# Attention with the scores formed a second time, transposed, in place of transposes of the weights

## The chip, the cores and the metric

One Trainium2 chip, one core of it. The metric is the device time of one execution in microseconds. The kernel before took 1352.43 us (median of 3 runs, 1346.89 to 1353.38).

## The reference

Three layers follow each other. Only the first is touched by the change.

```python
# q, k, v: (4, 8, 576, 64): 32 heads of 576 positions with 64 components
scores = (1 / sqrt(64)) * q @ k.T
scores = where(i // 64 >= j // 64, scores, -1e9)       # causal in blocks of 64
attn = exp(scores - max(scores, axis=-1))
attn = attn / (sum(attn, axis=-1) + 1e-9)
x = (attn @ v) reshaped to 2304 tokens x 512
x = softplus(x @ w_in) @ w_out                          # 512 -> 2048 -> 512
out = top-2 mixture of 8 experts of x                   # 512 -> 1024 -> 512 each
```

## The kernel before

All engines run programs of their own and meet at semaphores. The program has three stages: the attention over 32 heads, the dense layer in 6 groups of 384 tokens, and the experts. All of the change is in the attention.

A head's 576 positions make five items of queries (four of 128, one of 64); item i needs the first 128(i+1) keys (576 in the last). q and k come from memory transposed and are kept twice, as a rounded part and a remainder, because TensorE's fp32r format drops low bits.

For an item TensorE forms the scores (`score`: one matmul with `k_hi`, one with `k_lo`, both against `q_st`, whose 128 rows hold q rounded and its remainder, and a small bf16 one that adds the mask), VectorE takes the row maximum from PSUM (`row_max`), ScalarE takes the exponential with the maximum as bias and the row sums beside it (`exp`), TensorE transposes the weights in blocks of 128 (`transpose_probs`), ScalarE copies these to SBUF (`take_pT`), TensorE multiplies them with v (`weigh`), and VectorE scales the result by one over the row sum (`divisor`, `reciprocal`, `take_o`). After each two heads the result is transposed into `xT` (`transpose_x`, `take_xT`). These steps are written out as a software pipeline over ten items (two heads), and a loop repeats it 16 times.

The order of the transfers is SyncE's program (`load_pair`, L302 to L316). For each head it waits until the raw q and k of an earlier head have been split (`s_split_lo`), issues four transfers of q and k into the raw buffer (two buffers), in every second head a chunk of the dense layer's weights (`load_chunk`), and then, once the head before last in the same v buffer is done (`s_o`), two transfers of v (`load_v`; two buffers). `scale_q` on ScalarE, `split_hi` on VectorE and `split_lo` on GpSimd do the splitting, two heads ahead of the head that `weigh` is at.

TensorE's `weigh` waits for its head's v (`s_v`) before the first matmul of a head.

Of the kernel before, what the change touches and what calls it, by code (L numbers as in the profile page):

```python
# [21 lines left out]
ALU = mybir.AluOpType  # L22
ACT = mybir.ActivationFunctionType
X = mybir.AxisListType.X
ds = bass.ds

P = 128
# [3 lines left out]
PAIR = 2 * QT  # L31
PAIRS = HEADS // 2
XT_FIRST = 3
# [42 lines left out]
def build(nc, qT, kT, v, w_all, w_gate, w_noise, noise, out, x_sorted, y_packed):  # L76
    ctx = ExitStack()
    with ctx:
# [8 lines left out]
        mask_rows = sb("mask_rows", [P, P], BF16)  # L87
        mask_cols = sb("mask_cols", [P, DH], BF16)
# [18 lines left out]
        with ExitStack() as tmp:  # L107
            sb("hold", [P, 2 * WCOLS], FP32, tmp)
            q_raw = sb("q_raw", [P, 2, SEQ], FP32, tmp)
            k_raw = sb("k_raw", [P, 2, SEQ], FP32, tmp)  # L110
            q_st = sb("q_st", [P, 2, QT * P], FP32R, tmp)
            k_hi = sb("k_hi", [P, 2, SEQ], FP32R, tmp)
            k_lo = sb("k_lo", [P, 2, SEQ], FP32R, tmp)
            v_sb = sb("v_sb", [P, 2, QT, DH], FP32, tmp)
            probs = sb("probs", [P, QT, QT * P], FP32, tmp)
            probsT = sb("probsT", [P, QT, 4 * P], FP32, tmp)
            x_nat = sb("x_nat", [P, QT, P], FP32, tmp)
            neg_max = sb("neg_max", [P, QT], FP32, tmp)
            row_sum = sb("row_sum", [P, QT], FP32, tmp)
            den = sb("den", [P, QT], FP32, tmp)  # L120
            inv = sb("inv", [P, QT], FP32, tmp)
        W = sb("W", [P, 2, 2, WCOLS], FP32R)


        with ExitStack() as tmp:
# [40 lines left out]
        ps0123 = ctx.enter_context(nc.psum_tensor("ps0123", [P, 2048], FP32))  # L166
        ps01, ps23 = ps0123[:, 0:1024], ps0123[:, 1024:2048]
        ps4, ps5, ps6, ps7 = (ctx.enter_context(nc.psum_tensor(f"ps{n}", [P, 512], FP32)) for n in (4, 5, 6, 7))


        score_bank = [0, 1, 2, 3, 0, 2, 3, 0, 1, 2]
        scores = [ps0123[:, 512 * n:min(512 * n + 1024, 2048)] for n in score_bank]
        pT, o_ps, xT_ps = [ps4, ps5], ps6, ps7
# [8 lines left out]
        s_small = sem("s_small")  # L182
        s_loaded = [sem("s_loaded0"), sem("s_loaded1")]
        s_v = [sem("s_v0"), sem("s_v1")]
        s_scaled = sem("s_scaled")
        s_q_hi = sem("s_q_hi")
        s_k_hi = sem("s_k_hi")
        s_split_lo = sem("s_split_lo")
        s_scores = sem("s_scores")
        s_max = sem("s_max")  # L190
        s_exp = sem("s_exp")
        s_pT = sem("s_pT")
        s_pT_sb = sem("s_pT_sb")
        s_den = sem("s_den")
        s_inv = sem("s_inv")
        s_o = sem("s_o")
# [59 lines left out]

        def attention_pairs(eng, body):


            with eng.Fori(0, BATCH - 1) as b:  # L260
                with eng.Fori(0, HPB // 2) as p:
                    body(b * HPB + p * 2, b, p, False)
            b = BATCH - 1
            with eng.Fori(0, HPB // 2 - 1) as p:
                body(b * HPB + p * 2, b, p, False)
            body(b * HPB + HPB - 2, b, HPB // 2 - 1, True)
# [5 lines left out]
        def _(sp):  # L272
            def load_qk(h, s):
                for half in (0, DH):
                    sp.dma_start(q_raw[half:half + DH, s, :], qT[ds(h, 1), :, :].rearrange("a d s -> (a d) s"))\
                      .then_inc(s_loaded[s], 16)
                    sp.dma_start(k_raw[half:half + DH, s, :], kT[ds(h, 1), :, :].rearrange("a d s -> (a d) s"))\
                      .then_inc(s_loaded[s], 16)

            def load_v(h, s):  # L280
                sp.dma_start(v_sb[:, s, 0:4, :],
                             v[ds(h, 1), 0:4 * P, :].rearrange("a (t p) d -> p (a t) d", p=P)).then_inc(s_v[s], 16)
                sp.dma_start(v_sb[0:SEQ - 4 * P, s, 4, :],
                             v[ds(h, 1), 4 * P:SEQ, :].rearrange("a s d -> (a s) d")).then_inc(s_v[s], 16)
# [7 lines left out]
            wait(sp, s_zero, 4)  # L292
# [6 lines left out]
            for s in range(2):  # L299
                sp.wait_ge(s_split_lo, 2 * s + 2)  # L300
                load_qk(2 + s, s)

            def load_pair(it, last):

                for s in range(2):
                    if not last:
                        sp.wait_ge(s_split_lo, it * 4 + (2 * s + 6))
                        apart(sp)
                        load_qk(it * 2 + (4 + s), s)
                    if s == 1:  # L310
                        sp.wait_ge(s_w, it + 1)
                        apart(sp)
                        load_chunk(it + 1, 0)
                    sp.wait_ge(s_o, it * (2 * QT) + (QT * s + QT))
                    apart(sp)
                    load_v(it * 2 + (2 + s), s)  # L316

            with sp.Fori(0, PAIRS - 2) as it:
                load_pair(it, False)

                sp.dma_start(y_packed[ds(it * (2 * P) + ZERO_T * P, 2 * P), :].rearrange("(t p) n -> p t n", p=P),
                             x2T[:, :, :].rearrange("p k n -> p (k n)")[:, None, :].to_broadcast([P, 2, DM]))\
                  .then_inc(s_yzero, 16)
            load_pair(PAIRS - 2, True)

            sp.wait_ge(s_w, CPW)
# [11 lines left out]
        def _(pool):  # L338

            pool.memset(ident[:, :], 0.0).then_inc(s_const, 1)  # L340
            pool.memset(before[:, :], 1.0).then_inc(s_const, 1)
            pool.memset(ones[:, :], 1.0).then_inc(s_const, 1)
            pool.memset(mask_rows[:, :], 0.0).then_inc(s_const, 1)
            pool.memset(mask_cols[:, :], 0.0).then_inc(s_const, 1)
# [6 lines left out]
            pool.wait_ge(s_const, 8)  # L351
# [5 lines left out]
            pool.wait_ge(s_const, 10)  # L357
            pool.memset(mask_rows[0:1, 0:DH], 1.0).then_inc(s_const, 1)
            pool.memset(mask_cols[0:1, :], -8.0e9).then_inc(s_const, 1)
            pool.wait_ge(s_const, 12)  # L360

            def split_lo(h, s):

                pool.wait_ge(s_k_hi, h + 1)
                pool.tensor_tensor(k_lo[:, s, :], k_raw[:, s, :], k_hi[:, s, :].bitcast(FP32),
                                   ALU.subtract).then_inc(s_split_lo, 1)

                pool.wait_ge(s_split_lo, 2 * h + 1)
                pool.wait_ge(s_q_hi, h + 1)
                pool.tensor_tensor(q_st[DH:P, s, 0:SEQ], q_raw[DH:P, s, :], q_st[DH:P, s, 0:SEQ].bitcast(FP32),  # L370
                                   ALU.subtract).then_inc(s_split_lo, 1)
                pool.wait_ge(s_split_lo, 2 * h + 2)
# [15 lines left out]
            split_lo(0, 0)  # L388
            split_lo(1, 1)
            wait(pool, s_zero, 4)  # L390
            pool.dma_start(x_sorted[NE * CAP:ROWS, :],
                           zeros[:, :, :].rearrange("p k n -> p (k n)")).then_inc(s_xzero, 16)
            with pool.Fori(0, PAIRS - 1) as it:
                split_lo(it * 2 + 2, 0)
                split_chunk(it, 0, it + 1, 0, it * CH)
                split_lo(it * 2 + 3, 1)
            split_chunk(PAIRS - 1, 0, PAIRS, 0, (PAIRS - 1) * CH)

            def split_set(n, buf, free=None, lo=0, hi=CPW):


                for c in range(lo, hi):
                    if free:
                        free(c)
                    loads = (n - 1) * (CPW // 2) + (CPW + c // 2 + 1 if c % 2 == 0 else c // 2 + 1)
                    split_chunk(n * CPW + c, c % 2, loads, buf, c * CH)
# [10 lines left out]
            pool.wait_ge(s_xT_sb, 2 * PAIRS + 1)  # L417
# [46 lines left out]
        def _(act):  # L464
            for s in (s_y_sb, s_stored):
                act.sem_inc(s, FIRST)
            def exp(m, j):
                i, w, q = j % QT, item_w[j % QT], item_q[j % QT]
                act.wait_ge(s_max, m + 1)
                if not isinstance(m, int):  # L470
                    act.wait_ge(s_pT, m - 2)
                act.activation(probs[0:q, j % QT, 0:w], scores[j % PAIR][0:q, 0:w], ACT.Exp,
                               bias=neg_max[0:q, j % QT:j % QT + 1], scale=1.0,
                               accum_out=row_sum[0:q, j % QT:j % QT + 1]).then_inc(s_exp, 1)

            def take_pT(m, j):
                n = (j % QT + 1) * item_q[j % QT]
                act.wait_ge(s_pT, m + 1)
                wait(act, s_o, m - 1)
                act.activation(probsT[:, j % QT, 0:n], pT[j % 2][:, 0:n], ACT.Copy).then_inc(s_pT_sb, 1)  # L480

            def scale_q(h, s):

                act.wait_ge(s_loaded[s], h * 32 + (64 - 32 * s))
                act.activation(q_raw[:, s, :], q_raw[:, s, :], ACT.Copy, scale=0.125).then_inc(s_scaled, 1)
                wait(act, s_scores, QT * (h - 1))
# [695 lines left out]
```

## Time and profile before

| | |
|---|---|
| median of the runs | 1352.43 us |
| span of the profiled execution, first to last instruction | 1345.3 us |
| from the span to the median (start and end of an execution lie in it) | 7.1 us |
| attention, up to the last copy into xT | 279.6 us |
| one pair of heads in the loop | 16.5 us |
| TensorE, share of the span busy | 90% |

The profile has no total of its own for the profiled execution beside its span; 1345.3 us and the runs' 1346.89 to 1353.38 us bound what lies around it. A matmul's duration in the rows runs from its start to the modelled end, and neighbours overlap; what one costs in a stream is the distance from one start to the next.

### The profile page before, as it was taken

What the parts mean: (1) busy time and instruction counts of PE and PEld (TensorE: products, weight loads), DVE (VectorE), ACT (ScalarE), POOL (GpSimd) and SP (SyncE); (2) the same over time, 40 slices, a digit from 0 to 9 for tenths busy, and PEclk for the clock granted to TensorE, in tenths of its full rate; (3) what the DMA queues carried; (4) which work ended last, traced back from release to release, by engine and by line L of the source; (5) the groups of instructions that cost most, each with busy time, mean ns of one, the idle gap of its engine ahead of it and who ended that gap; (6) DMA issues with size and microseconds to landing.
All of it is one profiled execution on the core that took longest, in us unless ns stands there. A gap on an engine that the chain in (4) does not pass through costs nothing.

```text
span 1345.3 us, 25137 instructions
## 1 busy us (share of the span) xinstructions
PE 1210.0 (90%) x6838; PEld 1045.7 (78%) x6839; DVE 507.8 (38%) x1413; ACT 516.7 (38%) x1146; POOL 479.4 (36%) x482
## 2 busy tenths in 40 slices
PE   6999999989999999999993699929999999999980
PEld 5878888879999999998882588728788888888860
DVE  4666666664444444444554211101111111111133
ACT  5777777743434353434330122202222322232220
POOL 4444444453010010101463763677770005302205
PEclk9999999989999999999996799969999999999995
DMA  5444444322000010101132543344541113212418
GB/s 135 140 135 139 136 138 139 113 63 63 1 24 24 6 41 0 47 0 47 55 109 94 155 143 109 109 125 133 142 147 47 47 39 116 79 47 93 131 35 281
DMA packets 81401, 121.82 MB, mean 91 GB/s; under 512 B 30624, under 2 KB 30624, under 8 KB 81376
## 3 DMA queue, kind: packets, MB, share of 16 engines
q1 hardware_dynamic: 59920, 73.01, 19.1%
q10 hardware_dynamic: 14976, 27.27, 6.0%
q0 software_dynamic: 6480, 21.24, 4.7%
q8 instruction: 12, 0.20, 0.1%
q14 instruction: 13, 0.11, 0.0%
HBM read 86.61 MB, written 34.87 MB: 90 GB/s over the span
## 4 chain that ended last, share of the span: by engine, by line
PE 76%; DMA 6%; issue 6%; POOL 5%; ACT 3%; DVE 2%; SPq 0%; ACTq 0%; POOLq 0%; DVEq 0%
PE ps L1096 5%; PE ps L1098 5%; PE ps L1004 5%; PE ps L1097 5%; PE ps L1120 5%; PE ps L1122 5%; PE ps L1121 5%; PE ps L1020 5%; PE ps L1021 5%; PE ps L1006 5%; PE ps L1005 5%; PE ps L1019 5%; PE ps L957 5%; DMA stage<-w_all 4%; PE ps L1106 2%
## 5 line engine op out<-in xcount | busy, mean ns | idle before, releaser
L870 DVE TENSOR_TENSOR hT_lo<-ps,hT_hi 128x512 fp32r<-128x512 f32 x84 | 54.1, 687 | 465.4 <-ACT hT_hi L583 465.4
L385 POOL TENSOR_TENSOR W<-stage,W 128x512 fp32r<-128x512 f32 (+1 forms) x160 | 207.1, 1295 | 14.9 <-POOL W L383 2.8
L381 POOL TENSOR_SCALAR W<-stage 128x512 fp32r<-128x512 f32 x145 | 90.7, 626 | 259.1 <-PE ps L1122 135.2
L1096 PE MATMUL ps<-W,xs_hi 128*128 x336 | 138.5, 412 | 30.5 <-POOL W L385 30.5
L413 POOL DMA_INDIRECT x_sorted<-x,rows_of x36 | 37.0, 1027 | 298.6 <-DVE rows_of L769 289.5
L520 ACT ACTIVATE h_abs<-ps 128x384 f32<-128x384 f32 x96 | 47.2, 492 | 234.7 <-PE ps L1006 229.1
L1004 PE MATMUL ps<-x_hi,W 128*128 128x384 f32 x384 | 132.9, 346 | 3.9 <-DVE x_lo L704 3.9
L1098 PE MATMUL ps<-W,xs_lo 128*128 x336 | 135.0, 402 | 0.0
L1097 PE MATMUL ps<-W,xs_hi 128*128 x336 | 134.4, 400 | 0.0
L1120 PE MATMUL ps<-W,hT_hi 128*128 x336 | 130.9, 389 | 2.1 <-DVE hT_lo L870 2.1
L1122 PE MATMUL ps<-W,hT_lo 128*128 x336 | 130.7, 389 | 0.0
L1121 PE MATMUL ps<-W,hT_hi 128*128 x336 | 130.7, 389 | 0.0
L1006 PE MATMUL ps<-x_hi,W 128*128 128x384 f32 x384 | 130.2, 339 | 0.0
L1005 PE MATMUL ps<-x_lo,W 128*128 128x384 f32 x384 | 130.0, 339 | 0.0
L711 DVE SCALAR_TENSOR_TENSOR g_sb<-ps,h_abs 128x384 f32<-128x384 f32 x96 | 53.6, 558 | 200.6 <-ACT h_abs L524 199.3
L957 PE MATMUL ps<-v_sb,probsT 128*128 128x64 f32 (+1 forms) x960 | 116.0, 257 | 5.6 <-ACT probsT L480 5.2
L957 PEld LDWEIGHTS ps<-v_sb,probsT 128*128 128x128 f32 (+1 forms) x960 | 102.5, 173 | 15.7 <-issue 6.8
L1021 PE MATMUL ps<-W,g_lo 128*128 128x512 f32 x288 | 113.8, 395 | 0.0
L1020 PE MATMUL ps<-W,g_hi 128*128 128x512 f32 x288 | 113.5, 394 | 0.0
L1019 PE MATMUL ps<-W,g_hi 128*128 128x512 f32 x288 | 112.1, 389 | 0.1
L588 ACT ACTIVATE y_sb<-ps 128x512 f32<-128x512 f32 x42 | 25.1, 598 | 204.9 <-PE ps L1122 204.9
L1096 PEld LDWEIGHTS ps<-W,xs_hi 128*128 128x128 f32 x336 | 65.2, 194 | 44.9 <-issue 32.5
(150 smaller groups left out, 2378.0 us busy)
## 6 DMA issues: line engine op xcount, KB each, us to landing
stage<-w_all SPq DMA_DIRECT2D x160, 256.0 KB, 2.6
xs<-x_sorted ACTq DMA_DIRECT2D x44, 256.0 KB, 2.7
y_packed<-y_sb ACTq DMA_DIRECT2D x42, 256.0 KB, 2.1
q_raw<-qT SPq DMA_DIRECT2D x64, 144.0 KB, 2.9
k_raw<-kT SPq DMA_DIRECT2D x64, 144.0 KB, 3.0
y_packed<-x2T SPq DMA_DIRECT2D x14, 512.0 KB, 3.0
out<-y_high ACTq DMA_DIRECT2D x18, 256.0 KB, 4.9
v_sb<-v SPq DMA_DIRECT2D x32, 128.0 KB, 2.5
```

What stands on the lines that cost most here:

```text
L385: pool.tensor_tensor(W[:, buf, 1, ds(col, CH)], stage[:, slot, :], hi.bitcast(FP32), ALU.subtract).then_inc(s_w, 1)
L957: last = mm(o_ps[0:q, 0:DH], probsT[:, j % QT, b * q:(b + 1) * q], v_sb[:, s, b, :], start=b == 0, stop=b == i)
L1004: mm(h_ps[f % 2], w_hi, x_hi[:, k, :], start=k == 0, stop=False)
L1005: mm(h_ps[f % 2], w_hi, x_lo[:, k, :], start=False, stop=False)
L1006: last = mm(h_ps[f % 2], w_lo, x_hi[:, k, :], start=False, stop=k == KD - 1)
L1021: last = mm(acc[j], g_lo[:, f % RING, t], W[:, 1, 0, c], start=False, stop=f == FC - 1)
L1096: mm(o, x_h, w_hi, start=k == 0, stop=False)
L1097: mm(o, x_h, w_lo, start=False, stop=False)
L1098: last = mm(o, x_l, w_hi, start=False, stop=k == KD - 1)
L1120: mm(ey_ps[:, :], h_h, w_hi, start=f == 0, stop=False)
L1121: mm(ey_ps[:, :], h_h, w_lo, start=False, stop=False)
L1122: last = mm(ey_ps[:, :], h_l, w_hi, start=False, stop=f == EF - 1)
```

## The change

The scores of a head are formed twice. The first time they are as before in rows of queries, for the row maxima alone, with the items in the order 4, 3, 2, 1, 0. The second time they are formed transposed, keys in rows, three groups for each head, and the exponential of these is already what `weigh` needs, so that the transposes of the weights and their copies go. In the transposed form the row maximum lies along the columns and can't be a bias: the five columns of negated maxima, split into rounded part and remainder, are transposed by TensorE (`transpose_max`), spread by VectorE over ten rows of `q_two` (`shift`), and enter the scores as further contraction rows against ones in `k_two`. The mask enters in the same way through five rows. v has a column of ones, so that `weigh` gives the row sums as its 65th column, and VectorE normalizes a whole head at once (`norm`). ScalarE rounds q a second time into `q_two` (`round_q_again`) and takes over the copies into `xT`.

The loop over pairs is gone: all 32 heads are written out, in steps r in which TensorE works on the row scores of head r+2, the transposed scores of head r+1 and the weighing of head r. q and k have four slots for their split parts, the raw q and k two as before, v two as before.

```diff
 # SyncE
-            def load_pair(it, last):
-                for s in range(2):
-                    if not last:
-                        sp.wait_ge(s_split_lo, it * 4 + (2 * s + 6))
-                        load_qk(it * 2 + (4 + s), s)
-                    if s == 1:
-                        sp.wait_ge(s_w, it + 1)
-                        load_chunk(it + 1, 0)
-                    sp.wait_ge(s_o, it * (2 * QT) + (QT * s + QT))
-                    load_v(it * 2 + (2 + s), s)
+            for h in range(HEADS):
+                if h + 2 < HEADS:
+                    sp.wait_ge(s_round, 3 * h + 3)
+                    sp.wait_ge(s_low_part, 2 * h + 2)
+                    load_qk(h + 2, h % 2)
+                if h % 2 == 1 and h >= 3:
+                    wait(sp, s_w, h // 2 - 1)
+                    load_chunk(h // 2, h // 2 % 2)
+                if h >= 4:
+                    sp.wait_ge(s_o, h - 3)
+                    load_v(h - 2, h % 2)
...
 # ScalarE
+            def round_q_again(h):
+                act.activation(q_two[0:DH, h % SLOTS, 0:SEQ], q_raw[0:DH, h % 2, :], ACT.Copy).then_inc(s_round, 1)
+            def exp(h, g):
+                act.wait_ge(s_colT, 3 * h + g + 1)
+                if g == 0:
+                    wait(act, s_o, h - 1)
+                    act.activation(probsT[:, h % 2, 0:SEQ].rearrange("p (a n) -> p a n", a=2), colT_ps[0], ACT.Exp,
+                                   scale=0.125).then_inc(s_exp, 1)
...
+            for r in range(-1, HEADS + 2):
+                if r + 3 < HEADS:
+                    round_k(r + 3)
+                    round_q(r + 3)
+                if r + 1 < HEADS:
+                    exp(r + 1, 0)
+                if r >= 2:
+                    take_xT(r)
+                if r + 3 < HEADS:
+                    round_q_again(r + 3)
+                if r + 1 < HEADS:
+                    exp(r + 1, 1)
+                    exp(r + 1, 2)
...
 # TensorE
+            def weigh(h, i):
+                q = item_q[i]
+                if i == 0:
+                    pe.wait_ge(s_v[h % 2], 32 * (h // 2 + 1))
+                    wait(pe, s_o_sb, h)
+                pe.wait_ge(s_exp, 3 * h + (1, 2, 3, 3, 3)[i])
+                for t in range(i + 1):
+                    at = PT_AT[t] + (i - t) * P
+                    last = mm(o_ps[0:q, i, :], probsT[:, h % 2, at:at + q], v_sb[:, h % 2, t, :],
+                              start=t == 0, stop=t == i)
...
+            def column_scores(h, g):
+                s = h % SLOTS
+                wait(pe, s_exp, 3 * h + (0, 0, 1)[g])
+                if g == 0:
+                    parts = [(colT_ps[0][:, a, :], 0, slice(a * HALF, a * HALF + HALF)) for a in range(2)]
+                elif g == 1:
+                    parts = [(colT_ps[1][:, 0:448], 1, slice(P, SEQ)), (colT_ps[1][:, 448:512], 4, slice(4 * P, SEQ))]
+                else:
+                    parts = [(colT_ps[2][:, 0:320], 2, slice(2 * P, SEQ)), (colT_ps[2][:, 320:512], 3, slice(3 * P, SEQ))]
+                for o, t, q in parts:
+                    k = slice(t * P, t * P + P)
+                    mm(o, k_one[:, s, k], q_one[:, s, q], start=True, stop=False)
+                    if g == 0:
+                        pe.wait_ge(s_shift, h + 1)
+                    last = mm(o, k_two[0:K_COL, s, k], q_two[0:K_COL, s, q], start=False, stop=True)
+                last.then_inc(s_colT, 1)
```

Where the instructions stand now is shown at three places, all around the loading of one v. The first is SyncE before: the second half of the loop's body, for one head, with the semaphores that its rows wait for.

```order
L275 ISA [waits s_split_lo]
L275 DMA q_raw<-qT 64x576
L277 DMA k_raw<-kT 64x576
L275 DMA q_raw<-qT 64x576
L277 DMA k_raw<-kT 64x576
L311 REGISTER_ALU
L287 ISA [waits s_w]
L287 DMA stage<-w_all 128x512
L314 REGISTER_ALU
L281 ISA [waits s_o]
L281 DMA v_sb<-v 128x4x64
L283 ISA
```

The same on SyncE now, for h = 5, which loads q and k of head 7, a chunk, and v of head 3.

```order
L276 DMA q_raw<-qT 64x576 [waits s_low_part,s_round]
L278 DMA k_raw<-kT 64x576
L276 DMA q_raw<-qT 64x576
L278 DMA k_raw<-kT 64x576
L288 DMA stage<-w_all 128x512 [waits s_w]
L282 DMA v_sb<-v 128x4x64 [waits s_o]
L284 DMA v_sb<-v 64x64
```

The order of the issues is as before, but the first wait is now for three roundings of head 5 (`s_round`) and for its remainders (`s_low_part`), and the v behind it belongs to head 3, where it belonged to the same head as the split parts before.

The three roundings are ScalarE's. Its rows in step r = 2 are these (k and q of head 5 rounded, first exponential of head 3, copy into xT, the second rounding of head 5's q, the other exponentials of head 3).

```order
L477 ACTIVATE k_one<-k_raw 128x576 [waits s_colT,s_loaded1]
L480 ACTIVATE q_one<-q_raw 128x576
L489 ACTIVATE probsT<-ps 128x576 [waits s_o,s_colT]
L501 ACTIVATE xT<-ps 128x512 [waits s_xT]
L483 ACTIVATE q_two<-q_raw 64x576
L493 ACTIVATE probsT<-ps 128x512 [waits s_colT] x2
```

The last rounding of head 5 stands behind the first exponential of head 3 and behind the copy into xT.

On TensorE step r = 3 starts as follows: maxima of head 4, row scores of head 5, the first matmul of weighing head 3 (the row that waits for v), and what stands behind it up to the transposed scores of head 4.

```order
L955 MATMUL ps<-ident,max_cols 106x128 [waits s_xT_sb,s_max_cols]
L948 MATMUL ps<-k_one,q_one 128x288 [waits s_max,s_round,s_low_part]
L949 MATMUL ps<-k_two,q_two 128x288
L948 MATMUL ps<-k_one,q_one 128x288
L949 MATMUL ps<-k_two,q_two 128x288
L983 MATMUL ps<-v_sb,probsT 128x66 [waits s_exp,s_o_sb,s_v1]
L948 MATMUL ps<-k_one,q_one 128x512 [waits s_max]
L949 MATMUL ps<-k_two,q_two 128x512
L983 MATMUL ps<-v_sb,probsT 128x66 [waits s_exp]
L983 MATMUL ps<-v_sb,probsT 128x66
L948 MATMUL ps<-k_one,q_one 128x384 [waits s_max]
L949 MATMUL ps<-k_two,q_two 128x384
```

The wait for v stands ahead of all further work of the step: the row scores of three further items, the rest of the weighing, and the transposed scores of head 4, whose exponential is ScalarE's row L489 of the same step.

## Rows read from the trace of the kernel before

**Rows 1.** The page: the span, then the granted clock in 40 slices.
```profile
span 1345.3 us, 25137 instructions
...
PEclk9999999989999999999996799969999999999995
```

**Rows 2.** Busy time by stretch: PE, PEld, DVE, ACT, POOL; then clock, DMA share, GB/s.
```profile
100.00:200.00 100.00, 93.68 (x768) 80.62 (x767) 68.78 (x267) 72.34 (x204) 45.05 (x36) 1.00 0.47 136
```

**Rows 3.** SyncE's DMA issues in time: start us, us, line, tile.
```profile
30.09 0.47 SPq L275 DMA_DIRECT2D q_raw<-qT  x1
...
31.93 0.55 SPq L277 DMA_DIRECT2D k_raw<-kT  x1
...
33.51 0.37 SPq L281 DMA_DIRECT2D v_sb<-v  x1
34.08 0.48 SPq L283 DMA_DIRECT2D v_sb<-v  x1
...
46.62 0.47 SPq L275 DMA_DIRECT2D q_raw<-qT  x1
```

**Rows 4.** DMA issues of the attention, 30 to 270: KB, median us to landing.
```profile
k_raw<-kT SPq DMA_DIRECT2D x54, 144.0 KB, 2.9
...
v_sb<-v SPq DMA_DIRECT2D x29, 128.0 KB, 2.5
v_sb<-v SPq DMA_DIRECT2D x29, 16.0 KB, 2.3
```

**Rows 5.** Tile v_sb, 30 to 275: spread of its landing.
```profile
DMA to landing us min/median/max: 2.0/2.5/3.0
```

**Rows 6.** ACT groups by shape, 30 to 290: count, busy us, mean ns.
```profile
L472 ACT ACTIVATE probs<-ps,neg_max 64x576 f32<-64x576 f32 x30 | 21.7, 725 | 0.0
...
L485 ACT ACTIVATE q_raw<-q_raw 128x576 f32<-128x576 f32 x28 | 18.9, 676 | 0.0
...
L480 ACT ACTIVATE probsT<-ps 128x512 f32<-128x512 f32 x30 | 17.4, 582 | 0.0
...
L480 ACT ACTIVATE probsT<-ps 128x128 f32<-128x128 f32 x30 | 8.3, 278 | 22.6 <-PE ps L946 22.6
```

**Rows 7.** Timeline of one head: start us, us, engine, operation, count.
```profile
98.57 0.38 ACT L480 ACTIVATE probsT<-ps 128x256 f32<-128x256 f32 x1 [0.91 <-PE ps L946]
...
99.18 0.41 PE L957 MATMUL ps<-v_sb,probsT 128*128 128x64 f32 x2 [0.31 <-ACT probsT L480]
...
101.13 0.42 PEld L946 LDWEIGHTS ps<-ident,probs 128*128 128x128 f32 x4
...
103.58 0.97 PEld L957 LDWEIGHTS ps<-v_sb,probsT 128*128 128x128 f32 x8
...
105.26 0.66 PEld L957 LDWEIGHTS ps<-v_sb,probsT 128*64 128x64 f32 x10 [0.21 <-issue]
```

**Rows 8.** Two neighbouring 512-column matmuls of the expert stage, full clock.
```profile
757.17 0.40 PE L1096 MATMUL ps<-W,xs_hi 128*128 x1
757.40 0.39 PE L1097 MATMUL ps<-W,xs_hi 128*128 x1
```

**Rows 9.** Stretches around pauses of TensorE, columns as in rows 2.
```profile
279.00:282.40 3.40, 0.00 (x0) 0.00 (x0) 2.23 (x3) 2.76 (x4) 2.62 (x3) 0.95 0.00 0
282.40:288.80 6.40, 5.98 (x17) 5.10 (x18) 3.71 (x3) 1.71 (x4) 5.86 (x6) 0.50 0.33 92
902.10:905.70 3.60, 0.02 (x1) 0.03 (x1) 1.65 (x3) 1.30 (x3) 2.93 (x3) 1.00 0.61 201
906.90:910.00 3.10, 3.10 (x8) 2.40 (x8) 0.00 (x0) 0.00 (x0) 2.93 (x4) 0.50 0.34 89
910.50:913.50 3.00, 3.00 (x15) 2.47 (x14) 0.00 (x0) 0.41 (x1) 1.95 (x4) 1.00 0.44 122
1301.00:1302.90 1.90, 0.00 (x0) 0.00 (x0) 0.98 (x2) 1.08 (x2) 0.00 (x0) 1.00 0.36 138
```

**Rows 10.** Tile xT: ns min/median/max, first and last start.
```profile
L672 DVE COPY xT<-ps x32: 495/680/855, 30.6 to 279.1; 128x384 f32 x15, 128x192 f32 x15, 128x384 f32<-128x384 f32 x1, 128x192 f32<-128x192 f32 x1
```

More of the change, by code:

```diff
@@ L466, in _ @@
                 act.sem_inc(s, FIRST)
[L467 to L474, printed above, removed]
@@ L489, in pair @@
-            def pair(h0, b, p, last):
-                m0 = h0 * QT
-                for j in range(PAIR):
-                    if not last and j in (1, 6):
-                        scale_q(h0 + (2 + j // QT), j // QT)
-                    if not last or j + 3 < PAIR:
-                        exp(m0 + (j + 3), j + 3)
-                    if not last or j + 2 < PAIR:
-                        take_pT(m0 + (j + 2), j + 2)
-            act.preload_act_table_set("natural_log_exp_and_others")
-            scale_q(0, 0)
@@ new lines, in norm @@
+            def norm(h):
+                dve.wait_ge(s_o, h + 1)
+                dve.reciprocal(inv[:, :], o_ps[:, :, DH]).then_inc(s_inv, 1)
+                dve.wait_ge(s_inv, h + 1)
+                at = h % 2 * DH
+                dve.tensor_tensor(x_nat[:, h // 2 % 2, :, at:at + DH], o_ps[:, :, 0:DH],
+                                  inv[:, :, None].to_broadcast([P, QT, DH]), ALU.mult).then_inc(s_o_sb, 1)
+            dve.wait_ge(s_aux_sb, 4)
+            dve.wait_ge(s_aux, 5)
+            for r in range(-2, HEADS + 1):
+                if r >= 1:
+                    norm(r - 1)
+                if r + 2 < HEADS:
+                    row_max(r + 2, 0)
+                if 0 <= r + 1 < HEADS:
+                    shift(r + 1)
+                if r + 2 < HEADS:
+                    for n in range(1, QT):
+                        row_max(r + 2, n)
+                    columns(r + 2)
@@ L961, in transpose_x, with score @@
-            def transpose_x(h0, part):
-                pe.wait_ge(s_o_sb, h0 * QT + (QT + XT_FIRST + 1 if part == 0 else PAIR + 1))
-                apart(pe)
-                pe.wait_ge(s_xT_sb, h0 + (1 + part))
-                apart(pe)
-                at = 0
-                for i in (range(XT_FIRST), range(XT_FIRST, QT))[part]:
+            def score(h, n):
+                i, s = ITEMS[n], h % SLOTS
+                if n == 0:
+                    wait(pe, s_aux_sb, 4 if h == 1 else 0)
+                    pe.wait_ge(s_low_part, 2 * h + 2)
+                    pe.wait_ge(s_round, 3 * h + 3)
+                wait(pe, s_max, QT * h + (-1, 0, 1, 1, 2)[n])
+                q = slice(i * P, i * P + P)
+                if i == QT - 1:
+                    parts = [(score_ps[i][:, a, :], slice(a * HALF, a * HALF + HALF)) for a in range(2)]
+                else:
+                    parts = [(score_ps[i][:, 0:item_w[i]], slice(0, item_w[i]))]
+                for o, k in parts:
+                    mm(o, q_one[:, s, q], k_one[:, s, k], start=True, stop=False)
+                    last = mm(o, q_two[0:K_ROW, s, q], k_two[0:K_ROW, s, k], start=False, stop=True)
+                last.then_inc(s_scores, 1)
@@ L969, in transpose_x @@
+            def transpose_x(r):
+                part, pair = r % 2, (r - 2) // 2
+                wait(pe, s_o_sb, 2 * pair + 2)
+                wait(pe, s_shift, min(r + 2, HEADS))
+                wait(pe, s_xT_sb, r - 2)
+                for n, i in enumerate((range(4), (4,))[part]):
                     q = item_q[i]
-                    last = pe.transpose(xT_ps[:, at:at + q], x_nat[0:q, i, :], ident[0:q, 0:q])
-                    at += q
+                    last = pe.transpose(xT_ps[:, n * P:n * P + q], x_nat[0:q, pair % 2, i, :], ident[0:q, 0:q])
@@ L972, in transpose_x @@
                 last.then_inc(s_xT, 1)
-            def pair(h0, b, p, last):
-                m0 = h0 * QT
-                for j in range(PAIR):
-                    weigh(m0 + j, j, h0)
-                    if not last or j + 4 < PAIR:
-                        score(m0 + (j + 4), j + 4, h0 + (j + 4) // QT)
-                    if not last or j + 2 < PAIR:
-                        transpose_probs(m0 + (j + 2), j + 2)
-                    if j >= PAIR - 2:
-                        transpose_x(h0, j - (PAIR - 2))
```

400 lines of the change are left out of this document (198 added, 202 removed).

## The prediction

> **What bounds the kernel now.** I read the page first: the span is 1345.3 us, and the attention at its left end runs with the granted clock at full (the nines of the first slices, [rows 1]). The copies into xT bound that stage: the first is at 30.6 us, the last starts at 279.1 and ends at 279.6 [rows 10]. Everything after it, 1345.3 - 279.6 = 1065.7 us, is not touched, and I carry it over as it is.
>
> The second view is the busy time by stretch: in 100 us of the attention TensorE shows 93.7, ScalarE 72.3, VectorE 68.8, GpSimd 45.1 [rows 2]. TensorE's number flatters it, since a matmul's modelled end reaches past the start of the next. By distances between starts, a head costs it: 15 transposes at no more than 0.42/4 = 0.105, at most 1.6 us; weighing 10 x 0.97/8 + 5 x 0.66/10 = 1.5 us [rows 7]; row scores 2 x (0.12 + 0.12 + 0.17 + 0.23 + 0.35) and four masks, 2.5 us (a 512-column matmul is 0.23 after its predecessor [rows 8]; smaller ones scaled, none under the 0.12 of a weighing matmul); with the transposes into xT about 6 us. The loop takes (46.62 - 30.09)/2 = 8.27 us a head [rows 3]. So TensorE is the largest engine, and a quarter of a head is waiting between engines. SyncE issues v at 33.51 and 34.08, close behind q and k [rows 3], and it has landed 2.0 to 3.0 us later [rows 5]; that v is for a head which `weigh` reaches a head later, so nobody waits for it.
>
> **The change by its engines.** Of these sums none becomes the bound:
> - TensorE loses 15 transposes and four mask matmuls (about 2 us), keeps the weighing at 1.5 (66 columns for 64, still less than its weight loads), and gains the second scores: 4 x 0.13 + 2 x 0.20 + 2 x 0.14 + 4 x 0.12 = 1.7 us, one transpose more for the maxima. The sum is 1.8 + 1.7 + 1.5 + 0.4 = 5.4 us a head.
> - ScalarE loses five copies of transposed weights and the reading of the row sums, and has three exponentials (0.73 + 2 x 0.69, from 0.725 for 576 columns), three roundings of 0.68 and a copy into xT (0.58 for 512 columns, 0.28 for the small part, taken from the copies of 512 and 128 columns) [rows 6]: 4.6 us.
> - VectorE keeps its maxima and has few small instructions left, so less than the 68.8 x 0.0827 = 5.7 us a head of now; GpSimd keeps its two subtractions a head and a chunk every second one, 45.1 x 0.0827 = 3.7 us [rows 2].
>
> With some 0.3 us of waiting that is 5.7 us a head, 2.6 less than now, if nothing else ends last.
>
> **What ends last: v.** The SyncE rows of the new order decide. v of head r is issued behind q and k of head r+4, and these wait for the second rounding of head r+2. That rounding is in ScalarE's step r-1, behind the first exponential of head r, which needs the transposed scores of head r, which TensorE forms in step r-1 behind the first `weigh` of head r-1, which waited for v of head r-1. So each v hangs on the v before it, by a chain that goes through all of one step:
> - TensorE from the first matmul of `weigh` to the end of the first transposed scores: 2 x 0.23 (512 columns), 2 x 0.17 (384), 6 weighing matmuls x 0.12, 4 x 0.13 (288): 2.06 us [rows 7, 8].
> - Hand-off to ScalarE 0.23 (I take for each hand-off what rows 7 show from a copy's end at 98.95 to the matmul at 99.18).
> - ScalarE: exponential 0.73, copy into xT 0.43 on average, rounding 0.68 [rows 6]: 1.84. Nothing in between waits: the maxima and the ten rows of `shift` are done while TensorE stands.
> - Hand-off to SyncE 0.23; four issues at (31.93 - 30.09)/3 = 0.61: 2.45; the chunk in every second head, half of 0.7: 0.35; from the first to the second v issue 34.08 - 33.51 = 0.57 [rows 3].
> - Landing of the second v, 2.3 [rows 4], and hand-off to TensorE 0.23.
>
> Sum: 2.06 + 0.23 + 1.84 + 0.23 + 2.45 + 0.35 + 0.57 + 2.3 + 0.23 = 10.26 us a step. Buffers don't come into it: the v slot has been free for a head, and the remainders of a head, for which SyncE waits too, GpSimd can start on after ScalarE's first rounding, early in the step, with less than 3.7 us of work. The bounds: landing 2.0 to 3.0 [rows 5], copies into xT up to the 0.86 that VectorE's longest took [rows 10], which gives 9.9 to 10.9 (below nothing no term can go, since each is work that has to be done in turn). TensorE has 5.4 us of work in 10.26 and stands for nearly 5 us at each `weigh`.
>
> **The clock in these pauses.** This is the second term. In the trace, TensorE paused from 279.0 to 282.4 and the clock fell just before the end (mean 0.95); the next 6.4 us ran at 0.50, 1.2 GHz, and only then 2.4 GHz came back. After a pause from 902.1 to 905.7 the stretch 906.9 to 910.0 was at 0.50 and 910.5 to 913.5 at 1.00 again. A pause of 1.9 us at 1301.0 changed nothing [rows 9]. A pause of 5 us is longer than both that cost the clock, so I expect it to fall in nearly every step and to come back as late after the work starts again as in the two cases, 4.8 and 6.4 us. At 0.50 there were 8 matmuls of 512 columns in 3.1 us, at 1.00 15 in 3.0: 1.9 times as long each. The 2.06 us of the chain lie at the front of the work, so they become 3.9, and the step 12.1 us; what TensorE does behind the chain hides in the pause.
>
> The Trainium skill has the same thing as a rule (TensorE: Matmul & The Clock Gate, section "HAM oscillation — how this bites in real kernels"): where a burst of matmuls is shorter than the wait for the transfer behind it, the clock is throttled again in each round and every burst starts cold. It speaks against this change, and by it the steps are the 12.1 us above; without it they are 10.26. The rows on the three pauses agree with it, with the 1.9 us pause as the limit on its reach.
>
> **The sum.** The first two heads have their v from the start and are done at about 31 us, as now (first copy 30.6 us; the new constants cost VectorE and GpSimd some us at the start beside the loads, which I leave in the range, 0 to 4 us). Heads 2 to 27 hang on the chain: 26 x 12.1 = 315 us. The last four find v issued without q and k before it and go at 5.7: 23 us. The attention ends at 31 + 315 + 23 = 369 us against 279.6, 89 us later. Transition and dense layer as before: the pause and the slow 6 us behind it are there in both. The span is 1345.3 + 89 = 1434; with the 7 us by which the median of the runs stands above the span (1352.4), 1441 us.
>
> **Rivals.**
> - The chain with the clock kept up, or falling only in a few steps. For it: the 1.9 us pause changed nothing. Against it: both pauses over 3 us cost the clock [rows 9]. 26 x 10.26 + 54 (31 and 23 from the sum) = 321 us, 41 later: 1393 us; half the steps slow, 1417.
> - v is not late, and the kernel is faster: if the order on SyncE leaves v time, or a step overlaps in a way I miss, TensorE decides with 5.7 us a head: 31 + 30 x 5.7 = 202 us, 78 earlier, 1275 us. For it: TensorE, ScalarE and VectorE all lose work. Its condition is that v's transfers start some 5 us sooner relative to `weigh`; from a step of 8.7 us downward (26 x 8.7 + 54 = 280) it would be a gain. Against it: each link of the chain is a wait in the order or a place behind other work on one engine, and it has 10 us without the clock.
> - No change: a step of 8.4 to 8.9 us, at least 1.3 under the sum. Issues of 0.55 and landings of 2.0 give 9.7; I see no place for the rest.
>
> **How the numbers follow.** Chain with falling clock 0.60, chain with the clock up or partly so 0.24, v in time 0.12, no change 0.04. The predicted time is that of the first, 1441 us. The range takes in the first two with their bounds: below, 26 x 10.0 + 54, 34 us later, 1386; above, 12.1 + 0.6 in the chain and 4 us at the start, 1461, and a little for a clock that comes back later: 1465. Outside are the faster case and the ends, under 2 in 10. A measurement of this kernel can tell about 0.5% (7 us) from no change. Slower by more than that 0.84, within 0.03, faster 0.13.
>
> **What would show it.** In the profile after: the largest wait of TensorE is the first `weigh` matmul of a head for the transfer of v, about 5 us in each of 26 heads; starts of `weigh` 12 us apart, then four heads under 7; granted clock at 0.5 to 0.8 in the attention's slices, and 512-column matmuls 0.4 apart behind the pause; SyncE waiting for ScalarE's rounding, not for GpSimd, and 0.6 us between its issues; ScalarE and VectorE under half busy; the part from the last copy into xT to the end as long as now, 1066 us. Wrong is the first step if TensorE waits elsewhere or the heads are under 8 us apart; wrong is only the clock if they are 10 apart with the clock at 1.00.

## The result and the profile after

The changed kernel took 1512.46 us (median of 4 runs, 1501.46 to 1519.35) beside 1351.28 us for the kernel before on the same chip: 1.1185 times as long, 95% interval 1.1146 to 1.1224. The direction was as predicted, the size was not: 161 us where 89 were expected, and the time lies above the range.

First the page of the changed kernel, the span and the granted clock in 40 slices, beside [rows 1].

```profile
span 1499.8 us, 21817 instructions
...
PEclk9555767566569999999999958997999999999995
```

The span is cut in slices of 37.5 us. The row stands at 9 in the first slice; in the next eleven, up to 450 us, it stands at 5 to 7, so that the clock is at 1.2 GHz for most of the time; behind them it looks as before. The tile xT gives the end of the attention, as in [rows 10] (ns min/median/max, first and last start):

```profile
L501 ACT ACTIVATE xT<-ps x32: 279/676/1096, 47.1 to 432.0; 128x512 f32<-128x512 f32 x16, 128x64 f32<-128x64 f32 x16
```

With the 0.3 us of its last copy the attention ends at 432.3 us, 152.7 later than before, and the rest is 1499.8 - 432.3 = 1067.5 us against 1065.7. All of the loss lies in the attention. Its stretches, with the columns of [rows 2]:

```profile
42.80:152.00 109.20, 105.24 (x460) 97.61 (x460) 36.01 (x80) 32.41 (x56) 28.56 (x23) 0.50 0.29 84
...
152.60:162.60 10.00, 6.01 (x51) 5.57 (x50) 4.38 (x10) 4.32 (x7) 4.59 (x4) 0.98 0.37 100
163.00:176.00 13.00, 13.00 (x58) 12.03 (x58) 2.99 (x8) 3.66 (x7) 1.19 (x1) 0.50 0.34 98
350.00:432.00 82.00, 73.75 (x345) 68.19 (x344) 22.22 (x51) 21.28 (x36) 14.07 (x12) 0.54 0.15 39
432.00:1500.00 1068.00, 958.27 (x4806) 828.72 (x4806) 324.90 (x705) 321.74 (x601) 357.23 (x368) 0.95 0.26 80
```

This is the picture that the prediction did not have. From 42.8 to 152 us the clock is at 0.50 although TensorE shows 96% busy, and not in idle rounds of 5 us: it works nearly without a gap, slowly (four waits for v of 0.85 to 1.25 us lie in it). The row from 163 to 176 holds one head at 1.2 GHz: 13.0 us of work in 13.0 us. The waits from 40 to 440 us (total, times, longest) say how often v was late:

```profile
PE ps L983 <- DMA v_sb<-v: 46.1, 15, 4.8
...
SPq L276 <- ACT q_two L483: 156.9, 25, 8.6
```

TensorE's first `weigh` matmul (L983) waited for v 15 times and 46 us in all, where 26 waits of about 5 us were expected; SyncE's largest wait is ScalarE's second rounding (L483), as expected. Ten of the 15 waits took 2.9 to 4.8 us, and at each of these ten the clock fell; the other five took 0.6 to 1.25 us. Behind the ten it came back at very different times from the start of the work: once after 110 us, four times after 12.6 to 14.5, four times after about 19, and behind the last not until the attention's end. Most of that time no pause explains it, as these two stretches show:

```profile
262.80:281.70 18.90, 18.90 (x81) 17.72 (x81) 5.82 (x12) 4.25 (x8) 4.71 (x4) 0.50 0.23 68
372.70:421.30 48.60, 48.12 (x213) 44.88 (x213) 12.96 (x29) 11.84 (x20) 6.57 (x6) 0.50 0.08 23
```

One turn of the chain stands whole in the timeline (start us, us, engine, operation, count, idle before and its releaser), with rows between left out:

```profile
200.83 0.44 PE L983 MATMUL ps<-v_sb,probsT 128*128 128x66 f32 x2 [0.56 <-DMA v_sb<-v]
...
203.64 0.60 PE L996 MATMUL ps<-ident,x_nat 128*128 128x128 f32 x4
203.84 0.65 ACT L489 ACTIVATE probsT<-ps 128x576 f32<-128x576 f32 x1 [4.19 <-PE ps L972]
...
205.25 0.68 ACT L483 ACTIVATE q_two<-q_raw 64x576 fp32r<-64x576 f32 x1
...
205.96 0.47 SPq L276 DMA_DIRECT2D q_raw<-qT  x1
...
208.39 0.59 SPq L288 DMA_DIRECT2D stage<-w_all  x1
209.02 0.43 SPq L282 DMA_DIRECT2D v_sb<-v  x1
...
209.50 0.52 SPq L284 DMA_DIRECT2D v_sb<-v  x1
...
212.68 0.69 PE L983 MATMUL ps<-v_sb,probsT 128*128 128x66 f32 x2 [4.42 <-DMA v_sb<-v]
...
217.99 0.37 PE L996 MATMUL ps<-ident,x_nat 64*128 64x64 f32 x1
218.10 0.65 ACT L489 ACTIVATE probsT<-ps 128x576 f32<-128x576 f32 x1 [9.58 <-PE ps L972]
```

Every link of the predicted chain is there, from one late v to the next, 11.85 us apart with the clock up for TensorE's part: 2.81 on TensorE (200.83 to 203.64), 0.20 of hand-off, 2.09 on ScalarE, 3.57 to the second v issue (with a chunk), 3.18 to the matmul. Behind the pause of 4.42 us the clock is at 0.50 (until 227.1 us), and the same work of TensorE takes 212.68 to 217.99, 5.31 us. The first exponentials of heads 3 to 29 start from 46.25 to 391.02 us: 13.26 us a step.

### The profile page after: what moved, and what is told of

Same layout as the page of the kernel before. It is cut to its first block, busy times and chain, and to the rows that moved or that the text cites. A ratio compares the mean times of both kernels' runs of the same rounds, so it can differ in the third digit from the quotient of the medians.

```text
span 1499.8 us, 21817 instructions
## 1 busy us (share of the span) xinstructions
PE 1328.8 (89%) x6647; PEld 1171.0 (78%) x6648; DVE 478.4 (32%) x1038; ACT 452.6 (30%) x826; POOL 484.7 (32%) x486
## 4 chain that ended last, share of the span: by engine, by line
PE 76%; DMA 9%; POOL 5%; SPq 3%; ACT 2%; issue 2%; DVE 1%; POOLq 0%; ACTq 0%; DVEq 0%
PE ps L983 8%; PE ps L1044 4%; PE ps L1060 4%; PE ps L1061 4%; PE ps L1136 4%; PE ps L1046 4%; PE ps L1045 4%; PE ps L1059 4%; PE ps L1138 4%; PE ps L1137 4%; PE ps L1160 4%; PE ps L1162 4%; PE ps L1161 4%; DMA stage<-w_all 4%; PE ps L948 3%; DMA v_sb<-v 3%
## 5 line engine op out<-in xcount | busy, mean ns | idle before, releaser
L983 PEld LDWEIGHTS ps<-v_sb,probsT 128*128 128x128 f32 (+1 forms) x960 | 171.1, 262 | 62.1 <-DMA v_sb<-v 50.1
L983 PE MATMUL ps<-v_sb,probsT 128*128 128x66 f32 (+1 forms) x960 | 176.3, 347 | 47.5 <-DMA v_sb<-v 46.1
L390 POOL TENSOR_TENSOR W<-stage,W 128x512 fp32r<-128x512 f32 x160 | 207.2, 1295 | 13.3
L386 POOL TENSOR_SCALAR W<-stage 128x512 fp32r<-128x512 f32 x160 | 100.4, 628 | 288.4 <-PE ps L1162 131.8
L370 POOL TENSOR_TENSOR k_two<-k_raw,k_one 64x576 fp32r<-64x576 f32 x32 | 44.9, 1402 | 257.2 <-ACT k_one L477 257.0
L671 DVE TENSOR_REDUCE neg_max<-ps 128x1 f32<-128x512 f32 (+3 forms) x128 | 62.0, 491 | 199.4 <-PE ps L949 198.8
```

The lines of the kernel that those rows point to most:

```text
L390: pool.tensor_tensor(W[:, buf, 1, ds(col, CH)], stage[:, slot, :], hi.bitcast(FP32), ALU.subtract).then_inc(s_w, 1)
L983: last = mm(o_ps[0:q, i, :], probsT[:, h % 2, at:at + q], v_sb[:, h % 2, t, :], start=t == 0, stop=t == i)
```

## The experiments

The theory is that v is late through its place in SyncE's order, that this makes TensorE pause, and that the clock, which falls in the pauses or just behind them, does the rest. The rivals: the new work itself (small fp32 matmuls, second scores) takes 10 us and more a head or can't be run at 2.4 GHz whatever v does; and, once it was clear that v counts, that the clock's part is small.

### e1_v_first: v issued before q and k

```diff
 for h in range(HEADS):
+    if h >= 4:
+        sp.wait_ge(s_o, h - 3)
+        load_v(h - 2, h % 2)
     if h + 2 < HEADS:
         sp.wait_ge(s_round, 3 * h + 3)
...
-    if h >= 4:
-        sp.wait_ge(s_o, h - 3)
-        load_v(h - 2, h % 2)
```

> The only change against the changed kernel: SyncE issues v of head h-2 ahead of its wait for the roundings of head h, not behind it and behind four transfers of q and k. Theory A (the late v makes TensorE pause, the pause costs the clock, and at half clock TensorE's own work of a step, some 13 us, is the bound and the clock stays down): no wait for v, granted clock 1.00 in the attention from about the third head on, a step of 6.5 to 7.5 us (a full-clock step of the changed kernel has 7.4 us of TensorE's stream), attention done at 245 to 275 us, 1310 to 1350 us in all. Rival B (the clock is down because of the kind of matmuls in the new attention, whatever the pauses): still 0.5 to 0.7, steps near 13 us, 1480 to 1510 us. Rival C (something else in the chain, the remainders or the exponentials, sets the pace): clock up, steps near 10 us, about 1390 us.

Measured: 1335.34 us (median of 8 runs), 0.9909 times the kernel before, interval 0.9879 to 0.9938. That is 177 us less than the changed kernel, and about 1% less than the kernel before. The granted clock of its page, then its stretch of 200 us in the middle of the attention:

```profile
PEclk9999999989999999999995899969999999999995
```

```profile
60.00:260.00 200.00, 197.34 (x1545) 181.10 (x1544) 119.59 (x267) 103.06 (x184) 96.93 (x78) 1.00 0.50 139
```

No wait for v is left, the clock is at 1.00 in this stretch, and the first exponentials of two following heads show the step:

```profile
66.77 0.65 ACT L489 ACTIVATE probsT<-ps 128x576 f32<-128x576 f32 x1 [2.79 <-PE ps L972]
74.24 0.65 ACT L489 ACTIVATE probsT<-ps 128x576 f32<-128x576 f32 x1 [2.79 <-PE ps L972]
```

It is 7.47 us here. The order of one pair of transfers accounts for all of the loss, 1512 to 1335 us, and the first rival falls: the same matmuls take 7.5 us a head and ran at 2.4 GHz through these 200 us, in which nothing interrupted them.

### e2_v_late_once: one late v

The kernel of e1, but v of head 6 alone is issued in the old place.

```diff
-    if h >= 4:
+    if h >= 4 and h not in (8,):
...
+    if h in (8,):
+        sp.wait_ge(s_o, h - 3)
+        load_v(h - 2, h % 2)
```

> As e1, but for one head (head 6) v is issued as late as in the changed kernel. Theory A with the clock kept down by the work itself: one pause of 3 to 5 us at head 6, after which the clock stays at 0.50 for tens of us without any further wait for v, steps of 12 to 13 us meanwhile; 40 to 160 us over e1. Rival D (the clock comes back 5 to 6.5 us after the work starts again, as forecast): one step longer by the pause and some 4 us, 5 to 12 us over e1.

Measured: 1345.23 us (10 runs), ratio 0.9983, interval 0.9965 to 1.0000. The one wait, and the clock behind it (`weigh` is L986 in this kernel):

```profile
81.19 0.44 PE L986 MATMUL ps<-v_sb,probsT 128*128 128x66 f32 x2 [2.70 <-DMA v_sb<-v]
```

```profile
83.20:86.00 2.80, 2.80 (x14) 2.78 (x14) 0.35 (x1) 0.69 (x2) 0.04 (x1) 0.50 0.00 0
86.60:96.00 9.40, 9.33 (x74) 8.51 (x72) 5.08 (x13) 4.95 (x10) 2.82 (x2) 1.00 0.42 111
```

One late v costs a pause of 2.70 us and about 3 us at 1.2 GHz, then the clock is back, 5.2 us after the work started again. The last copy into xT starts 5 us later than in e1 (275.2 against 270.2 us); the medians lie 10 us apart. Here the short return held that the prediction had taken from [rows 9]. So the long stretch of the changed kernel needed another explanation than "one pause and it stays down".

### e3_fill: the pause filled with other matmuls

The changed kernel's order, with work of no use ahead of each `weigh` (it writes PSUM columns that nobody reads).

```diff
+FILL = 48
...
+    if c and r >= 2:
+        pe.wait_ge(s_o_sb, r)
+        for n in range(FILL):
+            mm(ps6[:, 384:512], ones[:, :], before[:, :], start=True, stop=True)
```

> The changed kernel with v as late as it is, and 48 small bf16 matmuls of constants (into unused PSUM columns) ahead of each weighing of heads 2 to 31, so that TensorE is not idle in the wait for v. Theory A: the clock stays at 1.00 in most of the attention; the chain of one v to the next is then what sets the step, 10.5 to 11.5 us with TensorE's part at full clock; attention done at 345 to 380 us, 1415 to 1455 us. Rival E (the clock is not what makes it slow, only the chain): no faster than the changed kernel, 1500 to 1580 us, since the small matmuls come on top. If the clock does fall, they cost 5 us a step more and it is slower than the changed kernel.

Measured: 1478.28 us, ratio 1.0980, interval 1.0954 to 1.1006. Its wait for v, and its copies into xT:

```profile
PE ps L984 <- DMA v_sb<-v: 26.6, 16, 2.7
```

```profile
L502 ACT ACTIVATE xT<-ps x32: 276/675/1092, 49.8 to 394.7; 128x512 f32<-128x512 f32 x16, 128x64 f32<-128x64 f32 x16
```

The value lies between the two expectations. More work for TensorE, and 34 us less time: the clock matters. But the attention still ends at 395 us: the chain stays, with steps of 10 to 11.9 us where the clock was up. The 34 us are a lower bound for the clock's part of the loss, since the clock still fell in places, and since in the heads without a wait for v the added matmuls, 2.7 us at 2.4 GHz, may themselves have set the step.

### e4_round_early: the chain made shorter

The second rounding of q moves ahead of the first exponential and the copy into xT on ScalarE.

```diff
     round_q(r + 3)
+    round_q_again(r + 3)
 if r + 1 < HEADS:
     exp(r + 1, 0)
 if r >= 2:
     take_xT(r)
-if r + 3 < HEADS:
-    round_q_again(r + 3)
```

> The changed kernel with ScalarE's second rounding of q moved ahead of the first exponential, so that SyncE's wait does not go through the exponential any more, but through GpSimd's remainders: v then lands some 10 us after ScalarE's step starts, whatever TensorE does. Theory A: with one early pause over 2 us the clock falls and stays down; then a step is TensorE's 12 to 13 us at half clock with hardly any wait for v, and the time stays within 3% of the changed kernel, 1470 to 1512 us. If no pause is long enough, steps of 9 us at full clock, about 1380 us. Rival E (only the chain): steps shorter by the 1.8 us that leave the chain, about 1460 us with the pauses still at each second head.

Measured: 1378.54 and 1386.00 us in two runs, 1406.12 and 1410.59 in two others. Theory A's 1470 to 1512 us and rival E's 1460 both missed; "no pause is long enough", 1380, came nearest, though the clock did fall in it. The attention of the profiled execution (1386.00) ends at 315 us. Three of its 17 waits for v, 18.6 us in all (`weigh` is L982 here), and the stretches behind the first and the last of them:

```profile
103.22 0.44 PE L982 MATMUL ps<-v_sb,probsT 128*128 128x66 f32 x2 [1.24 <-DMA v_sb<-v]
...
139.80 0.44 PE L982 MATMUL ps<-v_sb,probsT 128*128 128x66 f32 x2 [0.86 <-DMA v_sb<-v]
...
192.69 0.44 PE L982 MATMUL ps<-v_sb,probsT 128*128 128x66 f32 x2 [1.92 <-DMA v_sb<-v]
```

```profile
104.90:115.00 10.10, 10.10 (x48) 9.33 (x47) 2.31 (x8) 3.73 (x7) 1.17 (x1) 0.50 0.43 127
193.90:230.90 37.00, 37.00 (x166) 34.67 (x166) 11.89 (x28) 12.03 (x21) 8.44 (x7) 0.50 0.33 96
```

With the rounding out of it the chain is about as long as TensorE's own step: the steps are near 8.2 us with the clock up, and v is mostly late by under 1 us. The pause before 139.80 did nothing to the clock. Behind the one before 103.22 it was down for 10 us, behind the one before 192.69 for 37 us, in which TensorE never stood, so v was not late again. How long the clock stays down is thus not a matter of new pauses alone.

### e5_warm_start: dense work before the first head

The kernel of e1, with 64 bf16 matmuls of constants as TensorE's first instructions (again into columns that nobody reads).

> e1 (v issued first) with 64 small bf16 matmuls of constants ahead of everything else on TensorE, while q, k and the constants of the attention are still on their way; e1's 512-column matmuls were 0.43 us apart until 38 us and 0.31 to 0.33 from 49 us on, so that its first three to four heads ran at half clock. If the work before the first scores brings the clock up: the exponentials of the first heads 7 to 8 us apart from the start, attention done at 248 to 258 us against 270.5, 1314 to 1326 us against 1335. If the clock's rise depends on the work behind it alone, no gain: 1333 to 1340 us.

Measured: 1337.27 us (12 runs), ratio 0.9912, interval 0.9891 to 0.9933: no difference from e1 that can be told. In the profiled execution the clock came up under these matmuls and fell again. In the first row 33 matmuls stand in 3.5 us, in the second 34 in 1.8; the column of the clock, 1.00 in both, does not tell this (see the last section):

```profile
4.10:7.60 3.50, 3.43 (x33) 3.44 (x34) 1.54 (x3) 1.73 (x3) 2.87 (x6) 1.00 0.84 231
7.70:9.50 1.80, 1.80 (x34) 1.74 (x32) 1.80 (x2) 1.09 (x3) 1.72 (x2) 1.00 0.64 127
...
15.00:24.40 9.40, 9.30 (x34) 8.34 (x35) 4.62 (x11) 4.92 (x8) 3.49 (x4) 0.50 0.77 228
25.00:250.00 225.00, 222.16 (x1739) 204.12 (x1738) 134.28 (x300) 115.78 (x205) 110.89 (x90) 1.00 0.50 141
```

The clock fell about 14.5 us in, while the first heads waited for their data, and was back at 24.7. The last copy into xT starts at 259.3 us here and at 270.2 in e1, whose first heads ran slowly for longer; but the changed kernel, without the added matmuls, had its first heads as fast (last section), and the medians agree.

### e6_v_late_five and e7_late_five_again: the same pause at five places

The kernel of e1 with v late for heads 5, 10, 15, 20 and 25 (the condition of e2 with `(7, 12, 17, 22, 27)`), and the same kernel a second time.

> e1 with v late for five heads (5, 10, 15, 20, 25), single pauses apart from each other; in e2 a pause of 2.7 us cost the clock for 3.4 us only, while in the changed kernel it was down for 109 us after one of 2.9 us. If the time at half clock depends on the pause, all five are alike, 3 to 5 us at 0.50 and some 4 us each, 20 us over e1 (1355). If it depends on where in TensorE's work the clock falls, they differ, some over 10 us, and the total is 20 to 60 us over e1.

> The kernel of the study with v late in heads 5, 10, 15, 20 and 25, unchanged, once more: is the time at 1.2 GHz behind each pause set by the place in the program? If it is, the same five lengths come back within a few us (17, 6.6, 13.5, 3.3, over 10 us; time within 10 us of 1382.5). If it varies from one execution to the next, the lengths come in another order, and the time may lie anywhere between 1355 and 1395.

Measured: 1382.52 us in one run, then 1374.30 us (2 runs; ratio 1.0188, interval 1.0122 to 1.0254), 39 us over e1 in the second for five pauses. The first execution, its first late v (L986), and the clock behind its first and its last:

```profile
70.46 0.69 PE L986 MATMUL ps<-v_sb,probsT 128*128 128x66 f32 x2 [4.58 <-DMA v_sb<-v]
```

```profile
70.50:84.00 13.50, 13.50 (x59) 12.53 (x60) 3.23 (x9) 3.66 (x7) 1.50 (x2) 0.50 0.31 93
248.50:268.70 20.20, 20.20 (x86) 18.93 (x86) 6.24 (x13) 5.43 (x10) 4.70 (x4) 0.50 0.14 38
```

The second, with the stretches at 0.50 behind all five, and what stands behind the first:

```profile
70.10:83.70 13.60, 13.60 (x59) 12.63 (x60) 3.44 (x9) 3.66 (x7) 1.71 (x2) 0.50 0.31 94
83.90:90.00 6.10, 6.10 (x54) 5.86 (x52) 3.15 (x9) 3.31 (x6) 2.80 (x3) 1.00 0.04 8
115.50:121.20 5.70, 5.66 (x23) 5.45 (x24) 1.25 (x2) 0.24 (x1) 2.14 (x3) 0.50 0.27 70
159.60:172.50 12.90, 12.89 (x56) 11.92 (x57) 2.99 (x8) 3.66 (x7) 0.93 (x1) 0.50 0.28 88
...
206.80:210.20 3.40, 3.40 (x17) 3.38 (x16) 0.56 (x2) 1.10 (x2) 0.24 (x1) 0.50 0.00 0
248.10:261.10 13.00, 12.95 (x56) 11.98 (x57) 2.98 (x8) 3.66 (x7) 0.99 (x1) 0.50 0.16 46
```

Counted from the start of the work, four of the five lengths come back within 1 us at the same places; the fifth, 20 us in the first execution, is 13 in the second. Behind the three pauses of about 4.4 us, of the heads whose v stands behind a chunk, it took about 13 us of work without a gap, a whole head, until the clock rose (20 that one time); behind the two of about 2.6 us it took 5 to 6 (at the second of these the clock fell later and was down for 3.4). So the attention's own matmuls do bring the clock back, behind the short pauses about as soon as the 4.8 and 6.4 us that the prediction took from other stages, behind the long ones two to four times as late.

### e8_dense_behind: dense work behind the same five pauses

The kernel of e7, with 64 bf16 matmuls of no use behind each of the five waits.

```diff
                     wait(pe, s_o_sb, h)
+                    if h in (5, 10, 15, 20, 25):
+                        for n in range(64):
+                            mm(ps6[:, 384:512], ones[:, :], before[:, :], start=True, stop=True)
```

> The same five late loads of v, and right behind each wait for v, ahead of the weighing, 64 bf16 matmuls of constants with 128 columns, closely packed (they write PSUM columns that nobody reads). They cost 3.4 us at 2.4 GHz and some 7 us at 1.2 GHz by the 84 ns that one took on average at the start of the warm-start kernel, 64 in 5.4 us. Theory: the clock comes back by what TensorE does, and the small fp32 and fp32r matmuls of the attention are what keeps it down; then it is back within 8 us of the end of each of the five pauses, and the step with the pause costs 4 + 5 to 7 us more, all five alike: about 1385 us. Rival: when the clock comes back does not depend on the kind of work behind the pause; then the lengths at 1.2 GHz scatter from 3 to over 15 us as without these matmuls, and the time is 15 to 35 us above the kernel without them.

Measured: 1376.36 us (2 runs; ratio 1.0203, interval 1.0117 to 1.0290). The wait for v now stands ahead of the first of the added matmuls; then the stretches behind the five pauses:

```profile
70.83 6.01 PE L985 MATMUL ps<-before,ones 128*128 128x128 bf16 x64 [4.33 <-DMA v_sb<-v]
```

```profile
70.80:75.80 5.00, 4.97 (x49) 4.98 (x50) 0.00 (x0) 0.00 (x0) 0.00 (x0) 0.52 0.02 4
76.00:82.00 6.00, 6.00 (x55) 5.65 (x52) 1.70 (x4) 1.81 (x4) 0.00 (x0) 1.00 0.00 0
116.40:119.90 3.50, 3.50 (x35) 3.50 (x36) 0.00 (x0) 0.00 (x0) 1.97 (x3) 0.53 0.43 106
162.80:167.60 4.80, 4.76 (x45) 4.76 (x46) 0.00 (x0) 0.00 (x0) 0.00 (x0) 0.50 0.03 6
208.50:212.10 3.60, 3.60 (x37) 3.60 (x38) 0.00 (x0) 0.00 (x0) 1.95 (x3) 0.53 0.38 94
255.10:259.70 4.60, 4.60 (x44) 4.60 (x45) 0.00 (x0) 0.00 (x0) 0.00 (x0) 0.50 0.00 0
```

Behind pauses of about the same length the clock was back after 3.5 to 5.0 us in all five, where the attention's own work had taken about 13 in three and 5 to 6 in two. The expected 8 us were kept, and the rival falls, as far as one execution of each kernel with five pauses can show it: what TensorE does behind the pause counts for when the clock returns. That it alone decides is not shown: the same attention work took 5 to 6, 13 and 20 us. It is no cure: the time is that of e7, so that the 64 matmuls cost about what the clock gives back.

## Why the prediction was right or wrong

- **v ends last: right.** Each link was in the trace, and moving the two v transfers ahead (e1) took away all of the loss. The rest of the kernel took 1067.5 us, where 1065.7 were carried over.
- **The failed step: the clock "to come back as late after the work starts again as in the two cases, 4.8 and 6.4 us", so that "what TensorE does behind the chain hides in the pause".** Those two returns belonged to other stages, with other matmuls behind the pause [rows 9]; for a later return the range had 4 us. Behind pauses of over 4 us in the attention it took about 13 us (e7), in the changed kernel 12.6 to 19 and twice far longer (109 us at 0.50 from 42.8 to 152 us). At 1.2 GHz a head's whole work is 13.0 us; nothing of it hides in a pause, it becomes the bound itself, and the pause shrinks to 0.9 us or goes. That is why there were 15 waits instead of 26 and the time was yet longer. With the prediction's own 5.4 us a head the work would have been 5.4 x 1.9 = 10.3 us at 1.2 GHz and would have fitted into its step of 12.1; so the next term has a share in this. The Trainium skill (TensorE: Matmul & The Clock Gate, section "HAM oscillation — how this bites in real kernels") has each burst start cold after such a wait; the trace agrees on that at the ten waits of 2.9 to 4.8 us, but its example counts 1.67 us at the low clock per round, and here 3.3 to 109 us were measured, so the measurement decides.
- **A mis-sized term: the weighing.** The prediction counted a row of the trace as a matmul [rows 7]. A weighing matmul, fp32, is two rows: the 32 heads with 15 weighing matmuls each stand as 960. So the chain has 12 x 0.12 instead of 6 x 0.12, and TensorE's part is 2.81 us where 2.06 were worked out (its products add up to 2.04). A head's weighing is 20 x 0.97/8 + 10 x 0.66/10 = 3.1 us, not 1.5, and a head costs 7.4 us (e1's step) where 5.4 were worked out; for the other 0.4 us no row was singled out. The same slip made the kernel before look as if a quarter of a head were waiting; with the weighing at 3.1, its TensorE needs some 7.5 of the 8.27 us. With v's landing and hand-off of 3.18 instead of 2.53 the chain shown above is 11.85 us, for which the prediction's terms give 10.76 (it has the longer copy and a chunk). At 1.2 GHz the TensorE part is 5.31, not 3.9. The chain's upper bound is mis-summed too: a landing of 3.0 for 2.3 and a copy of 0.86 for 0.58 in every second head give 11.1, not 10.9; the range would have been some 5 us wider, which does not reach the measured time.
- **In numbers.** The sum missed 152.7 - 89 = 64 us: 26 steps of 13.26 instead of 12.1, 30 us; the last four heads at 46 us from their first `weigh` instead of 23, since the clock was still down without any wait for v, 23 us; `weigh` of head 2 at 41.75 instead of 31 us, 11 us.
- **The rivals.** "Clock stays up" was wrong on the clock, and e3 had steps of 10 to 11.9 us where it was up. "v in time" named the right condition, but its 1275 us had the half-sized weighing in it, 1.5 us in each of 30 heads: e1 made the condition true and took 1335.

Open: why the clock stayed down for 109 us at the start of the changed kernel, and for 37 us in e4 behind a pause of only 1.92 us, where 5 to 20 us of the same work brought it back in e2, e6 and e7. The time varies even without a pause: at the start of the program the changed kernel and e1 do the same work, and TensorE was fast from about 26 us on in the one and from about 49 us on in the other (last section). That the dense matmuls of e8 would end the long stretches too was not tried.

## What to carry to other kernels

Follow a transfer's place in its queue back to what the instructions ahead of it wait for: if that chain passes through the consumer of the transfer before, it is a loop whose length is the step, and the cheapest cure is to issue the transfer ahead of the waits that it does not need. When TensorE pauses, don't price the pause alone: price the stage's whole work at 1.2 GHz, and don't take the clock's time of return from another stage; with the same matmuls it was anything from 5 to 110 us here. Before multiplying a count in the code by a duration in the trace, check that the trace's count is the same.

## What the runs showed of the hardware

- A late transfer, a pause of 2.5 to 4.5 us, cost about 8 us on average (five of them 39 in e7, 1374.3 against 1335.3): the pause, and the work behind it at 1.2 GHz. Behind the three pauses of over 4 us the clock came back after about 13 us (once, in e6, 20) of the attention's fp32 and fp32r matmuls, behind the two of about 2.6 us after 5 to 6; in e8, with bf16 matmuls of 128 columns in the same places, after 3.5 to 5.0 us.
- Of e4's 17 waits for v, the eleven of 0.6 to 0.95 us did nothing to the clock; behind five of the six of 1.16 to 2.00 us it fell (1.16, 1.24, 1.53, 1.92 and 2.00), behind the one of 1.37 us it did not. The pause of 1.9 us in the kernel before did nothing either [rows 9].
- At the start of a program the column of the granted clock does not tell the speed. From 26 to 35 us the changed kernel (first row) and e1 (second row) do the same work and both read 1.00, but there are 72 matmul rows in the one and 44 in the other; e1 has 7.7 per us later (1545 in 200 us) and 4.9 per us here:

```profile
26.00:35.00 9.00, 8.93 (x72) 8.44 (x72) 5.75 (x13) 3.56 (x7) 6.14 (x6) 1.00 0.43 133
```

```profile
26.00:35.00 9.00, 9.00 (x44) 8.74 (x44) 2.38 (x7) 2.69 (x5) 3.30 (x3) 1.00 0.28 89
```
